# A fused scan, expert and gated-MLP kernel: three small matmul groups go by output rows on column tiles of the array

## Chip, cores and metric

One core of a Trainium2 chip. The metric is the device time of one execution in microseconds; the kernel before takes 1447.45 us (median of three runs, 1446.87 to 1448.59).

## What is computed

Three layers in a row, all in float32. A gated linear scan over 768 positions for 4 batches and 8 heads of 48 elements; then a soft mixture of 4 experts with 1024 hidden units; then a layer that multiplies two projections and sends them through two more matrices.

```python
# scan, for each batch and head (q, k, v, f_logit: 4 x 8 x 768 x 48)
f = 1 / (1 + np.exp(-f_logit))
for t in range(S):
    state = f[:, :, t, :, None] * state + einsum('bhd,bhe->bhde', k[:, :, t], v[:, :, t])
    y[:, :, t] = einsum('bhd,bhde->bhe', q[:, :, t], state)
# experts: x is y as 3072 x 384
p = domain_probs / (domain_probs.sum(-1, keepdims=True) + 1e-9)
for e in range(4):
    out += p[:, e:e+1] * (np.maximum(x @ w1[e], 0) @ w2[e])
# last layer
result = ((out @ m2w1) * (out @ m2w2)) @ w3 @ w_out
```

## The kernel before, in words

A list of stages (`schedule`, line 36) is written out once, and every engine walks through it in the same order and runs its own part of each stage; semaphores join the engines. So the order on each engine is fixed.

The scan works on 16 pairs of heads (4 batches, 4 pairs each), one pair after the other, in eleven stages each: `qk_scale`, seven `level` stages, `k_turn`, `update`, `y`. The 768 positions are six chunks of 128. A pair of heads lies on 112 partitions: 48 rows of one head, a gap to row 64, 48 rows of the other. The `level` stages build the 128x128 score blocks inside each chunk, by blocks of 1, 2, 4, ... 64 positions. For the first six levels the matmuls (line 578) already go by halves of the output rows: 64 columns of weights for output rows 0 to 63, then 64 for rows 64 to 127, with 64 moving columns each; the seventh level (line 569) uses 128 columns of weights. After each level VectorE scales q and k (lines 836, 838) and copies the scores out of PSUM under a mask (line 857).

`k_turn` transposes k by chunk (line 589). `update` (line 600) multiplies k and v of five chunks: weights of 128 rows and 112 columns, 96 moving columns. VectorE makes the running states of it (lines 867 and 873). `y` (lines 610 to 622) makes the outputs, in two PSUM banks of three chunks each. For every chunk but the first there is one matmul of q with the state (line 616: 112 rows, 128 columns of weights, 96 moving columns), and for every chunk two of the scores with v, one for each head (line 620: 128 rows, 128 columns of weights, 48 moving columns). GpSimd then scales v in place by the diagonal (line 1012), and VectorE adds the bank to it (line 883). `turn` (line 628) transposes the finished y to x.

The operands of all these matmuls are plain float32, and each one appears in the trace as two passes, that is two weight loads (PEld LDWEIGHTS) and two MATMULs: the 10 passes of line 600 in one `update` are its five matmuls.

The expert and MLP part (`first`, `second`) runs in 320 steps for a batch, group, half of the positions and tile of hidden units. A step of the experts has 9 matmuls into `hps` and 9 into `acc`, all written by the helper `products` (lines 454 to 457), with operands split into a high and a low float32r part and 384 moving columns; each is one pass. GpSimd makes the low part of the weights (line 1019), VectorE that of h (line 938). The scan of batch 0 comes first, with the product of w3 and w_out as filling work on TensorE; the scan of each later batch runs one stage per expert step of the batch before it, so that its TensorE work stands between steps of 18 matmuls.

Of the kernel before, what the change touches and what calls it, by code (L numbers as in the profile page):

```python
# [12 lines left out]
P = 128  # L13
LEVELS = [1, 2, 4, 8, 16, 32, 64]
NL = len(LEVELS)
HALF = P // 2
SPLITS = 4
WEIGHT_STEP = 2
LOAD_AHEAD = 2
# [16 lines left out]
def schedule(B, PAIRS, CH, KT, NTB, FT, E):  # L36
# [5 lines left out]
    def add(stage, *args):  # L42
        plan.append((stage, args))
# [64 lines left out]
    def weights_first():  # L108
        add("wout_load")
        yield  # L110
        yield
        for piece in range(SPLITS):
            add("wout_split", piece)
# [15 lines left out]
        yield  # L129
        for piece in range(SPLITS):  # L130
            add("half_split", 0, 0, 0, piece)
# [50 lines left out]
    for t in range(len(steps) + LAG):  # L182
# [28 lines left out]
        if t < len(steps):  # L211
# [3 lines left out]
            if (g, s) == (E - 1, FT + LAG):  # L215
                add("split_x2", b, 0)
            if s < SPLITS:
                add("half_split", b, g, 1, s)
            if nb < B:
                if s in (3, 4):  # L220
                    add("half_load", nb, ng, 0, "ab"[s - 3])
                if s >= per_group - SPLITS:
                    add("half_split", nb, ng, 0, s - (per_group - SPLITS))
                if s == per_group - 3:
# [8 lines left out]
def build(nc, qT, kT, fT, q_nat, k_nat, v_nat, probs, w1, w2, m2w1, m2w2, w3T, w_out, masks_in, ident_in, own_head_in, outT):  # L233
    B, H, D, S = qT.shape
# [4 lines left out]
    ROWS = 64 + D  # L239
# [11 lines left out]
    UD = 2 * D  # L251
    assert D == 48 and H * D == DM and W_A == W_B and S % P == 0 and CH % NTB == 0 and TB <= 512
    SPLIT_W = W_ALL // SPLITS
    plan, steps = schedule(B, PAIRS, CH, KT, NTB, FT, E)
# [4 lines left out]
    with ExitStack() as ctx:  # L259

        def sb(name, shape, dt=F32):
            return ctx.enter_context(nc.sbuf_tensor(name, shape, dt))
# [11 lines left out]
        table_probe = sb("table_probe", [P, 1])  # L274
        masks = sb("masks", [P, sum(HALF // s for s in LEVELS)], I32)
        probs_sb = sb("probs_sb", [P, N // P, E])
# [6 lines left out]
        kT_sb = [sb(f"kT{i}", [P, CH - 1, ROWS]) for i in range(2)]  # L283
# [6 lines left out]
        vy_sb = sb("vy_sb", [P, CH, DM])  # L290
# [30 lines left out]
        bank_of, bank_user_before, hps_user = {}, {}, {}  # L321
# [115 lines left out]
        def wait_bank(eng, use):  # L437

            before = bank_user_before[use] if use in bank_user_before else use
            if before is None:  # L440
                return
            kind, *args = before
            if kind == "level":
                eng.wait_ge(selected.sem, selected.at(*args))
            elif kind == "k_turn":
                eng.wait_ge(kT_copied.sem, kT_copied.at(*args))
            elif kind == "update":
                eng.wait_ge(state_done.sem, state_done.at(args[0], 0))
            elif kind == "y":
                eng.wait_ge(y_added.sem, y_added.at(*args))  # L450
            else:
                eng.wait_ge(x_lo_made.sem, x_lo_made.at(*args))

        def products(eng, bank, l_hi, l_lo, r_hi, r_lo, start, stop):
            eng.matmul(bank, l_hi, r_hi, start=start, stop=False)  # L455
            eng.matmul(bank, l_hi, r_lo, start=False, stop=False)  # L456
            return eng.matmul(bank, l_lo, r_hi, start=False, stop=stop)  # L457
# [91 lines left out]
        def tensor_program(pe):  # L549
            for stage, args in plan:  # L550
                if stage == "level":
                    n, li = args
# [11 lines left out]
                    for c in range(CH):  # L564
                        j = c % HC
                        bank = bank_of["level", n, li, c // HC]
                        if size == HALF:
                            out = bank[:, j * P:(j + 1) * P].rearrange("p (t m i) -> p t m i", t=2, i=size)
                            mm = pe.matmul(out, K[0:ROWS, c * P:(c + 1) * P], right[:, :, c, :, 1, :], start=True, stop=True)
                            continue  # L570


                        blocks = HALF // size // 2
                        for half in range(2):
                            rows, ms = slice(half * HALF, (half + 1) * HALF), slice(half * blocks, (half + 1) * blocks)
                            out = bank[rows, j * P:(j + 1) * P].rearrange("p (t m i) -> p t m i", t=2, i=size)[:, :, ms, :]
                            keys = K[0:ROWS, c * P + half * HALF:c * P + (half + 1) * HALF]
                            mm = pe.matmul(out, keys, right[:, :, c, ms, 1, :], start=True, stop=True)  # L578
                    mm.then_inc(level_done.sem, 1)
                elif stage == "k_turn":  # L580
                    n, = args
# [10 lines left out]
                elif stage == "update":  # L592
                    n, = args
                    b, hp = divmod(n, PAIRS)
# [2 lines left out]
                        pe.wait_ge(v_loaded.sem, v_loaded.at(b))  # L597
                    wait_bank(pe, ("update", n))
                    for c in range(CH - 1):
                        mm = pe.matmul(bank_of["update", n][0:ROWS, c * UD:(c + 1) * UD], kT_sb[n % 2][:, c, :],  # L600
                                       vy_sb[:, c, hp * UD:(hp + 1) * UD], start=True, stop=True)
                    mm.then_inc(update_done.sem, 1)
                elif stage == "y":
                    n, = args
                    b, hp = divmod(n, PAIRS)
                    sc, state, q_b = scores[n % 2], states[n % 2], q_both[n % 2]
# [3 lines left out]
                    for t in range(2):  # L610
                        wait_bank(pe, ("y", n, t))
                        bank = bank_of["y", n, t]
                        for j in range(HC):
                            c = t * HC + j
                            if c:
                                pe.matmul(bank[:, j * UD:(j + 1) * UD], q_b[0:ROWS, c - 1, :], state[0:ROWS, c - 1, :],  # L616
                                          start=True, stop=False)
                            for a in range(2):
                                vc = slice((2 * hp + a) * D, (2 * hp + a + 1) * D)
                                mm = pe.matmul(bank[:, (2 * j + a) * D:(2 * j + a + 1) * D], sc[:, c, a, :], vy_sb[:, c, vc],  # L620
                                               start=c == 0, stop=c == 0 or a == 1)
                        mm.then_inc(y_done.sem, 1)
                elif stage == "turn":
                    b, kt, tb = args
# [6 lines left out]
                elif stage == "w34_product":  # L631
                    ft, part = args
                    (wo_hi, wo_lo), (w3_hi, w3_lo) = wr
                    bank = acc[ft % KT][:, 0:DM]
# [4 lines left out]
                    for k in range(part * FT // 2, (part + 1) * FT // 2):  # L639
                        lc, rc = ft % 3 * F + k * P, k * DM  # L640
                        mm = products(pe, bank, w3_hi[:, lc:lc + P], w3_lo[:, lc:lc + P],
                                      wo_hi[:, rc:rc + DM], wo_lo[:, rc:rc + DM], k == 0, k == FT - 1)
                    if part:
                        mm.then_inc(w34_done.sem, 1)
                elif stage == "first":
# [5 lines left out]
                    for which in range(1 if g < E else 2):  # L651
# [16 lines left out]
                        for k in range(KT):  # L668
                            if ft == 0 and g == 0:
                                pe.wait_ge(x_lo_made.sem, x_lo_made.at(b, k, tb))  # L670
                            if ft == 0 and g == E and which == 0:
                                pe.wait_ge(x2_lo_made.sem, x2_lo_made.at(b, tb, k))
                            wc = which * W_A + k * FH * P + fl * P
                            mm = products(pe, hps[bank_no][:, 0:TB], hi[:, wc:wc + P], lo[:, wc:wc + P],
                                          xh[:, k, cols], xl[:, k, cols], k == 0, k == KT - 1)
# [4 lines left out]
                elif stage == "second":  # L680
# [7 lines left out]
                    for m in range(KT):  # L688
# [14 lines left out]
                        mm = products(pe, acc[m][:, 0:TB], w_hi, w_lo, hi[:, :], lo[:, :], ft == 0, ft == FT - 1)  # L703
# [91 lines left out]
        def vector_program(dve):  # L795
            for stage, args in plan:
# [26 lines left out]
                elif stage == "level":  # L823
# [16 lines left out]

                    mb = HALF // hb
                    at_mask = sum(HALF // s for s in LEVELS[:li])
# [203 lines left out]
        @block.tensor  # L1046
        def _(eng):
            tensor_program(eng)
# [28 lines left out]
```

## Time and profile before

| | us |
|---|---|
| median of three runs | 1447.45 |
| the profiled execution, device time | 1446.87 |
| its span, first to last instruction | 1445.0 |
| TensorE matmuls busy in it | 1369.8 (95%) |
| VectorE busy | 719.0 (50%) |
| GpSimd busy | 496.4 (34%) |
| ScalarE busy | 365.4 (25%) |

The span and the device time of the profiled execution differ by 1.9 us. A busy share of TensorE is the union of matmuls whose ends are modelled and which overlap one another, so what a matmul costs is read from the distance between the starts of neighbours, not from its own duration. Weight loads (PEld) run beside matmuls.

### The profile page before, as it was taken

What the parts mean: (1) busy time and instruction counts of PE and PEld (TensorE: products, weight loads), DVE (VectorE), ACT (ScalarE), POOL (GpSimd) and SP (SyncE); (2) the same over time, 40 slices, a digit from 0 to 9 for tenths busy, and PEclk for the clock granted to TensorE, in tenths of its full rate; (3) what the DMA queues carried; (4) which work ended last, traced back from release to release, by engine and by line L of the source; (5) the groups of instructions that cost most, each with busy time, mean ns of one, the idle gap of its engine ahead of it and who ended that gap; (6) DMA issues with size and microseconds to landing.
All of it is one profiled execution on the core that took longest, in us unless ns stands there. A gap on an engine that the chain in (4) does not pass through costs nothing.

```text
span 1445.0 us, 23603 instructions
## 1 busy us (share of the span) xinstructions
PE 1369.8 (95%) x9880; PEld 1332.8 (92%) x9880; DVE 719.0 (50%) x1190; ACT 365.4 (25%) x662; POOL 496.4 (34%) x420
## 2 busy tenths in 40 slices
PE   3778899999999999999999999999999999999998
PEld 2778799989999899999999989998999999999998
DVE  8997765763333567665233377667223222222222
ACT  1112222212232312121333312121223223223321
POOL 3312433444340425262441243253523134234310
PEclk9999999999999999999999999999999999999999
DMA  7421623031120533130311252211212032123100
GB/s 192 127 72 45 202 67 102 25 100 41 59 88 17 173 91 93 32 114 11 99 44 44 72 184 69 80 45 56 72 49 66 18 115 84 38 76 99 44 1 33
DMA packets 68361, 109.80 MB, mean 76 GB/s; under 512 B 5152, under 2 KB 43168, under 8 KB 68256
## 3 DMA queue, kind: packets, MB, share of 16 engines
q1 hardware_dynamic: 68256, 108.30, 24.8%
q8 instruction: 78, 1.28, 0.4%
q14 instruction: 27, 0.22, 0.0%
HBM read 103.51 MB, written 4.77 MB: 75 GB/s over the span
## 4 chain that ended last, share of the span: by engine, by line
PE 76%; DVE 9%; DMA 5%; POOL 5%; issue 2%; SPq 2%; ACT 1%; POOLq 0%; DVEq 0%; ACTq 0%
PE hps L455 13%; PE hps L457 12%; PE hps L456 12%; PE acc L455 10%; PE acc L457 10%; PE acc L456 10%; DMA kn_sb<-k_nat 5%; PE ring L578 2%; PE ring L620 2%; DVE scores L857 2%; POOL w_half_lo L1019 2%; DVE qqk_sb L836 2%; PE ring L616 1%; POOL qn_sb L987 1%; DVE qqk_sb L838 1%
## 5 line engine op out<-in xcount | busy, mean ns | idle before, releaser
L1019 POOL TENSOR_TENSOR w_half_lo<-raw,w_half_hi 128x768 fp32r<-128x768 f32 x156 | 291.3, 1871 | 368.9 <-ACT w_half_hi L750 368.8
L455 PE MATMUL hps<-x_hi,w_half_hi 128*128 128x384 f32 x1152 | 401.0, 348 | 8.6 <-POOL w_half_lo L1019 3.2
L457 PE MATMUL hps<-x_hi,w_half_lo 128*128 128x384 f32 x1152 | 387.2, 336 | 0.0
L456 PE MATMUL hps<-x_lo,w_half_hi 128*128 128x384 f32 x1152 | 387.1, 336 | 0.0
L776 ACT ACTIVATE h_hi<-hps 128x384 fp32r<-128x384 f32 x256 | 126.0, 492 | 726.8 <-PE hps L457 726.8
L938 DVE SCALAR_TENSOR_TENSOR h_lo<-hps,h_hi 128x384 fp32r<-128x384 f32 x256 | 141.6, 555 | 242.3 <-ACT h_hi L776 242.3
L457 PE MATMUL acc<-h_hi,w_half_lo 128*128 128x384 f32 x768 | 257.1, 335 | 0.0
L455 PE MATMUL acc<-h_hi,w_half_hi 128*128 128x384 f32 x768 | 256.7, 334 | 0.0
L456 PE MATMUL acc<-h_lo,w_half_hi 128*128 128x384 f32 x768 | 256.7, 334 | 0.0
L455 PEld LDWEIGHTS hps<-x_hi,w_half_hi 128*128 128x128 f32 x1152 | 217.1, 188 | 17.5 <-issue 7.9
L456 PEld LDWEIGHTS hps<-x_lo,w_half_hi 128*128 128x128 f32 x1152 | 217.3, 189 | 0.0
L457 PEld LDWEIGHTS hps<-x_hi,w_half_lo 128*128 128x128 f32 x1152 | 217.1, 188 | 0.0
L836 DVE TENSOR_TENSOR qqk_sb<-qqk_sb,f_sb 112x768 f32<-112x768 f32 x105 | 124.3, 1184 | 62.7 <-PE ring L578 48.1
L455 PEld LDWEIGHTS acc<-h_hi,w_half_hi 128*128 128x128 f32 x768 | 144.4, 188 | 0.0
L457 PEld LDWEIGHTS acc<-h_hi,w_half_lo 128*128 128x128 f32 x768 | 144.3, 188 | 0.0
L456 PEld LDWEIGHTS acc<-h_lo,w_half_hi 128*128 128x128 f32 x768 | 144.3, 188 | 0.0
L932 DVE TENSOR_TENSOR h_f<-hps,a_sb 128x384 f32<-128x384 f32 x64 | 35.7, 557 | 196.2 <-PE hps L457 172.1
L750 ACT CAST w_half_hi<-raw 128x768 fp32r<-128x768 f32 x160 | 132.1, 828 | 0.7 <-DMA raw<-w 0.7
L857 DVE COPY_PREDICATED scores<-masks,ring 128x384 f32<-128x384 int32 x202 | 129.8, 703 | 0.0
L578 PEld LDWEIGHTS ring<-qqk_sb 112*64 112x64 f32 x2004 | 70.5, 144 | 64.1 <-issue 29.4
L1026 POOL TENSOR_TENSOR x_acc<-weighted,x_acc 128x384 f32<-128x384 f32 x72 | 78.9, 1125 | 134.1 <-DVE weighted L974 134.1
L578 PE MATMUL ring<-qqk_sb 112*64 112x64 f32 x2004 | 82.2, 233 | 43.6 <-DVE scores L857 23.1
(107 smaller groups left out, 1325.2 us busy)
## 6 DMA issues: line engine op xcount, KB each, us to landing
raw<-w SPq DMA_DIRECT2D x64, 768.0 KB, 4.5
raw<-m2w SPq DMA_DIRECT2D x16, 768.0 KB, 4.5
p_bc<-probs_dram SPq DMA_DIRECT2D x16, 384.0 KB, 3.7
vy_sb<-v_nat SPq DMA_DIRECT2D x4, 1152.0 KB, 10.7
qn_sb<-q_nat SPq DMA_DIRECT2D x24, 192.0 KB, 2.4
kn_sb<-k_nat SPq DMA_DIRECT2D x24, 192.0 KB, 2.6
outT<-x_acc SPq DMA_DIRECT2D x8, 576.0 KB, 3.2
f_sb<-fT SPq DMA_DIRECT2D x30, 144.0 KB, 3.1
```

The lines of the kernel that those rows point to most:

```text
L455: eng.matmul(bank, l_hi, r_hi, start=start, stop=False)
L456: eng.matmul(bank, l_hi, r_lo, start=False, stop=False)
L457: return eng.matmul(bank, l_lo, r_hi, start=False, stop=stop)
L578: mm = pe.matmul(out, keys, right[:, :, c, ms, 1, :], start=True, stop=True)
L750: act.copy(wr[half][0][:, cols], raw[:, cols]).then_inc(w_hi_made.sem, 1)
L776: act.activation(h_hi[:, :], hps[t % 2][:, 0:TB], ACT.Relu).then_inc(h_hi_made.sem, 1)
L836: dve.tensor_tensor(v[:, 0:2, :, 1, :], v[:, 0:2, :, 1, :], left.unsqueeze(1).to_broadcast([ROWS, 2, m, hb]), ALU.mult)
L857: dve.copy_predicated(out, mask, data).then_inc(selected.sem, 1)
L932: dve.tensor_tensor(hf, hps[1][:, 0:TB], a, ALU.mult).then_inc(ab_done.sem, 1)
L938: dve.scalar_tensor_tensor(lo[:, :], hps[t % 2][:, 0:TB], 0.0, hi[:, :].bitcast(F32), ALU.max, ALU.subtract).then_inc(h_lo_made.sem, 1)
L1019: pool.tensor_tensor(lo[:, cols], raw[:, cols], hi[:, cols].bitcast(F32), ALU.subtract).then_inc(w_lo_made.sem, 1)
L1026: pool.tensor_tensor(xa, weighted[:, m, :], xa, ALU.add).then_inc(summed.sem, 1)
```

## The change

The matmuls of `update` and `y` keep their operands, their number of moving columns and their PSUM places, but each is cut by output rows, and each part is put on its own column tile of the array. One matmul of line 600 becomes two (output rows 0 to 63, weights of 64 columns; rows 64 to 111, weights of 48). One matmul of line 616 or 620 becomes four of 32 output rows, with 32 columns of weights each. The parts of one matmul follow each other in the instruction stream. Semaphores, waits and the order of the stages stay.

```diff
+QUARTERS = [slice(r, r + 32) for r in range(0, P, 32)]
...
                     for c in range(CH - 1):
-                        mm = pe.matmul(bank_of["update", n][0:ROWS, c * UD:(c + 1) * UD], kT_sb[n % 2][:, c, :],
-                                       vy_sb[:, c, hp * UD:(hp + 1) * UD], start=True, stop=True)
+                        for r in (slice(0, HALF), slice(HALF, ROWS)):
+                            mm = pe.matmul(bank_of["update", n][r, c * UD:(c + 1) * UD], kT_sb[n % 2][:, c, r],
+                                           vy_sb[:, c, hp * UD:(hp + 1) * UD], start=True, stop=True,
+                                           tile_position=(0, r.start))
...
                             if c:
-                                pe.matmul(bank[:, j * UD:(j + 1) * UD], q_b[0:ROWS, c - 1, :], state[0:ROWS, c - 1, :],
-                                          start=True, stop=False)
+                                for r in QUARTERS:
+                                    pe.matmul(bank[r, j * UD:(j + 1) * UD], q_b[0:ROWS, c - 1, r], state[0:ROWS, c - 1, :],
+                                              start=True, stop=False, tile_position=(0, r.start))
                             for a in range(2):
                                 vc = slice((2 * hp + a) * D, (2 * hp + a + 1) * D)
-                                mm = pe.matmul(bank[:, (2 * j + a) * D:(2 * j + a + 1) * D], sc[:, c, a, :], vy_sb[:, c, vc],
-                                               start=c == 0, stop=c == 0 or a == 1)
+                                for r in QUARTERS:
+                                    mm = pe.matmul(bank[r, (2 * j + a) * D:(2 * j + a + 1) * D], sc[:, c, a, r], vy_sb[:, c, vc],
+                                                   start=c == 0, stop=c == 0 or a == 1, tile_position=(0, r.start))
```

## Rows read from the trace of the kernel before

**Rows 1.** The page: busy time by engine, and the chain that ended last.

```profile
PE 1369.8 (95%) x9880; PEld 1332.8 (92%) x9880; DVE 719.0 (50%) x1190; ACT 365.4 (25%) x662; POOL 496.4 (34%) x420
...
PE 76%; DVE 9%; DMA 5%; POOL 5%; issue 2%; SPq 2%; ACT 1%; POOLq 0%; DVEq 0%; ACTq 0%
```

**Rows 2.** Busy time by stretch: window, its length, PE, PEld, DVE, ACT, POOL.

```profile
150.00:330.00 180.00, 172.56 (x1480) 164.17 (x1481) 124.90 (x193) 37.46 (x68) 72.85 (x68) 0.99 0.31 91
330.00:490.00 160.00, 159.29 (x942) 158.48 (x941) 49.75 (x94) 50.72 (x94) 53.45 (x37) 1.00 0.17 55
```

**Rows 3.** What TensorE waited for after 150 us: total us, times, longest.

```profile
PE ring L578 <- DVE scores L857: 14.0, 15, 2.7
PE ring L578 <- DVE qqk_sb L820: 4.3, 3, 4.0
PE hps L455 <- POOL w_half_lo L1019: 3.2, 8, 0.9
```

**Rows 4.** A group of TensorE instructions by line and shape: count, busy us, mean ns.

```profile
L620 PE MATMUL ring<-vy_sb,scores 128*128 128x48 f32 x336 | 47.5, 264 | 0.1
```

**Rows 5.** TensorE timeline around one y stage: start us, duration us, what, count.

```profile
193.80 0.34 PE L457 MATMUL acc<-h_hi,w_half_lo 128*128 128x384 f32 x1
...
194.35 0.43 PE L616 MATMUL ring<-state,q_both 112*128 112x96 f32 x2
...
195.02 0.43 PE L616 MATMUL ring<-state,q_both 112*128 112x96 f32 x2
...
197.94 0.34 PE L456 MATMUL hps<-x_lo,w_half_hi 128*128 128x384 f32 x1
```

**Rows 6.** TensorE timeline around one update stage.

```profile
189.65 0.33 PE L457 MATMUL acc<-h_hi,w_half_lo 128*128 128x384 f32 x1
189.82 1.13 PE L600 MATMUL ring<-vy_sb,kT 128*112 128x96 f32 x10
...
190.99 0.34 PE L456 MATMUL hps<-x_lo,w_half_hi 128*128 128x384 f32 x1
191.17 0.33 PE L457 MATMUL hps<-x_hi,w_half_lo 128*128 128x384 f32 x1
```

**Rows 7.** TensorE timeline around one level stage, which already goes by halves.

```profile
203.86 0.34 PE L457 MATMUL acc<-h_hi,w_half_lo 128*128 128x384 f32 x1
204.13 0.92 PE L578 MATMUL ring<-qqk_sb 112*64 112x64 f32 x24
...
205.26 0.34 PE L456 MATMUL hps<-x_lo,w_half_hi 128*128 128x384 f32 x1
```

**Rows 8.** The same level's start, windows ending at 204.14, 204.28 and 204.33 us.

```profile
204.13 0.28 PE L578 MATMUL ring<-qqk_sb 112*64 112x64 f32 x2
...
204.13 0.34 PE L578 MATMUL ring<-qqk_sb 112*64 112x64 f32 x4
...
204.13 0.40 PE L578 MATMUL ring<-qqk_sb 112*64 112x64 f32 x6
```

**Rows 9.** Timeline of one k_turn's transposes: in a window ending at 185.80, and whole.

```profile
185.65 0.36 PE L589 MATMUL ring<-ident,qqk_sb 112*128 112x112 f32 x2
...
185.65 0.64 PE L589 MATMUL ring<-ident,qqk_sb 112*128 112x112 f32 x5
```

**Rows 10.** VectorE and GpSimd from that update to after that y; idle time before.

```profile
190.99 0.66 DVE L867 TENSOR_TENSOR state<-ring,own_head 112x480 f32<-112x480 f32 x1 [0.41 <-PE ring L600]
191.68 1.39 DVE L873 SCALAR_TENSOR_TENSOR state<-state,f_sb 112x96 f32<-112x96 f32 x4
...
197.94 0.68 POOL L1012 TENSOR_TENSOR vy_sb<-vy_sb,diag 128x288 f32<-128x288 f32 x1 [1.34 <-PE ring L620]
...
198.72 0.46 DVE L883 TENSOR_TENSOR vy_sb<-ring,vy_sb 128x288 f32<-128x288 f32 x1 [1.55 <-POOL vy_sb L1012]
199.10 0.55 DVE L938 SCALAR_TENSOR_TENSOR h_lo<-hps,h_hi 128x384 fp32r<-128x384 f32 x1
```

**Rows 11.** What VectorE waited for from 55 to 150 us.

```profile
DVE vy_sb L883 <- POOL vy_sb L1012: 7.7, 6, 2.4
```

## The prediction, made before the changed kernel ran

> **What bounds the kernel now.** I read the busy times first. TensorE has matmuls in 95% of the span, VectorE is next with 50%, and TensorE holds 76% of the chain that ended last [rows 1]. An average over stages can mislead, so the stretches come next: from 330 to 490 us TensorE is busy 159.29 of 160 us, and from 150 to 330, where scan stages stand between the expert steps, 172.56 of 180 [rows 2]. Third, what it waits for: after 150 us all its waits are small, the largest being 14.0 us in 15 waits of a level for VectorE's masked copy [rows 3]. No wait is for y or the update. So from 150 us on, time taken off TensorE's stream comes off the end, and time added to it is added. Before 150 us the scan of batch 0 runs nearly alone, and there a y can matter in another way: VectorE's add waits for GpSimd, which waits for y, 7.7 us in six waits [rows 11].
>
> Next, what the three groups cost [rows 4]. A mean of 264 ns for a pass of y is not its price, since passes overlap; the price is the distance of starts. A chunk of y (two passes of line 616, four of line 620) goes from 194.35 to 195.02, 0.67 us or 111 ns a pass, although line 616 moves 96 columns and line 620 only 48 [rows 5]. Moving columns do not set that pace; the 128 columns of weights, common to both, can. The whole y, from the last expert matmul before it (193.80) to the second after it (197.94), takes 4.14 us; without it these two would be two plain steps of 0.17 to 0.18 us apart [rows 5, 6], so y costs 3.79 us for its 34 passes (4 for the first chunk, 6 for each of five). Update in the same way: 189.65 to 190.99, less 0.35, is 0.99 us for 10 passes [rows 6].
>
> **What the trace says of column tiles.** The levels already use two. One level has 24 passes, and costs 203.86 to 205.26 less 0.35, that is 1.05 us [rows 7]. Its start shows how they run: at 204.13 one MATMUL starts, and in a window that ends at 204.14 there are two, so they start within some 10 ns of each other; both together last 0.28 us, and then each 0.06 us brings two more, 0.28, 0.34, 0.40 [rows 8]; the whole is 0.92 = 0.28 + 11 x 0.058 [rows 7]. So there are 12 slots of 58 ns with two passes in each, 0.70 us, and 1.05 - 0.70 = 0.35 us is lost on entering and leaving the tiles. I take 0.35 us for every change from whole array to tiles and back.
>
> TensorEngine Tiling (Array Packing) of the Trainium skill, section Tiling Modes (Key Properties), says that a change of tiling mode drains the engine; the 0.35 us agrees, and without it the sum below would be 11 us better.
>
> What sets 58 ns, 64 columns of weights or 64 moving columns, these rows can't tell. Moving columns cost something in float32: the transposes of k move 112, and three more of them take 0.64 - 0.36 = 0.28 us, 93 ns each, 0.83 ns a column [rows 9]. That is near 58/64 = 0.91 ns. So I price a pass on a tile by its moving columns at 0.91 ns: 44 ns for 48, 87 for 96; a load of 32 columns would be 29 ns and lies beside.
>
> **The change part by part.**
>
> y. 34 passes become 136, 34 on each of four tiles. If the four run beside one another as the two of a level do, the first chunk takes 4 x 44 = 0.17 us and each other chunk 2 x 87 + 4 x 44 = 0.35, so 1.92 in all, 2.27 with the 0.35 for entering and leaving. Against 3.79 that saves 1.52 us. Bounds: with loads alone setting the pace (29 ns), 34 x 0.029 + 0.35 = 1.34, a saving of 2.45; with only two passes at a time, as much as any row shows, 2 x 1.92 + 0.35 = 4.19, a loss of 0.40. I take four: two streams side by side cost each other nothing in the level.
>
> Update. 10 passes become 20, 10 on each of two tiles, with 96 moving columns still: 10 x 0.087 + 0.35 = 1.22 against 0.99, a loss of 0.23. (If 64 columns of weights set the pace: 0.58 + 0.35 = 0.93, a gain of 0.06.) Here the tiles halve the weight columns but not the moving ones, so almost nothing is won and the two switches are paid. VectorE stands in front of its state step and waits 0.41 us for update [rows 10]; it would wait 0.23 longer, but y reads the states only after 18 more matmuls, about 3.1 us; the state step with its four sums ends at 193.07 [rows 10] and y starts after 193.80, so 0.7 us of cover remains. Were it gone, 0.23 us more would be added a pair.
>
> What follows y. GpSimd's product and VectorE's add come after each bank: for the second, the product from 197.94 and the add from 198.72, with GpSimd idle 1.34 and VectorE 1.55 us before, and then h_lo from 199.10 [rows 10]. These start when a bank of y ends, so they move forward with it; h_lo is next needed by the step after next, one step (about 3.1 us) after y's end. The two banks would come 1 us apart rather than 2; product (0.68 us) and add (0.46 us) still fit in between. No wait, DMA or queue is moved, so nothing else is priced.
>
> Sum. 1.52 - 0.23 = 1.29 us a pair, 16 pairs, 20.6 us. All are counted: in batch 0 VectorE waits behind y [rows 11], so an earlier y moves what follows. Against the profiled execution, 1446.87 us (span 1445.0 and 1.9 around it), that is 1426.3; the median shown lies 0.6 us higher, so 1427.
>
> **The rivals.**
>
> Two at a time. A matmul's two passes share a tile and stand next to each other in the stream, and so do the eight passes of its four parts. If a second pass that must wait holds back all that comes after it, the parts overlap only end to start: each part then costs one pass time, a chunk 4 x (87 + 2 x 44) = 0.70 us, y 4.19, which is slower than before by 0.40. With update's 0.23 that is 0.63 x 16 = 10 us, 1457. It decides from the point where fewer than 2.4 tiles work on average (one after the other the passes of y take 7.7 us; update's loss leaves 3.79 - 0.23 - 0.35 = 3.2 for them). Against it: in strict order the level's first slot would hold one pass and there would be 13 slots, 0.28 + 12 x 0.058 = 0.98 us, and the row says 0.92 with two at once [rows 7, 8]. For it: to fill four tiles the engine must reach past six held-back instructions at once, in the level past two.
>
> TensorE: Matmul & The Clock Gate of the Trainium skill, Part 3 (The mechanism), says that MATMULs start and end in strict program order, which would lead here; the level's pairs speak against it for the two passes of a float32 matmul.
>
> A limit on dispatch. The densest stream in the trace is 24 passes in 0.70 us, 29 ns each. If that is a limit of the engine's front and not of the tiles, y takes 136 x 0.029 + 0.35 = 4.3 us, 0.5 more than now, and the kernel 1459. Against it, two MATMULs start within some 10 ns [rows 8].
>
> The same page, Part 1, names a floor of about 25 ns from start to start however few columns move; by it y would be 136 x 0.025 + 0.35 = 3.75 us, with update a loss of 0.2 us a pair and 1450. The two starts within 10 ns speak against it across tiles.
>
> Part of the way. Three tiles at a time give y 2.9 us and 1437; four with batch 0 left out, because VectorE sets its pace there, 12 x 1.29 = 15 us and 1431.
>
> Loads set the pace. The two lower bounds give 2.51 x 16 = 40 us, 1407.
>
> The change doesn't do what it says: the tiles run one after the other. Then y is 40 x 0.087 + 96 x 0.044 + 0.35 = 8.1 us, update 2.1, and the kernel 1532; the level's pairs speak against it.
>
> **How the numbers follow.** Four tiles at a time 0.60; part of the way 0.14; loads set the pace 0.05; two at a time or a limit on dispatch 0.18; tiles one after the other 0.02; 0.01 for a balance near zero. The likeliest gives 1427. The range 1412 to 1458 leaves out the case of loads, the serial case and some of the dispatch limit. A measurement here can tell about 0.2% from no change, 2.9 us: faster 0.79, the same 0.03, slower 0.18.
>
> **What would show it.** Right: a chunk of y after the change is 0.35 us from start to start, with four MATMULs of line 616's successor starting together; the whole y, measured between the same expert matmuls, is 2.3 us and update 1.2. A chunk of 0.70 us means two at a time; steady distances of 29 ns mean dispatch; 0.17 us a chunk means loads. If y shrinks and the end doesn't move, new waits of the levels for VectorE or of line 455 for line 1019 must have grown beyond the 14.0 and 3.2 us of now. The weakest step is the leap from two tiles to four.

## The result, and the profile after

The changed kernel takes 1430.06 us (median of 4 runs, 1429.30 to 1431.78), beside 1447.16 us for the kernel before in the same comparison: a ratio of 0.9878 (95% interval 0.9863 to 0.9893). 1427 had been predicted. The profiled execution after took 1429.30 us with a span of 1427.5.

The page of after, busy time by engine, its instruction queue, and the chain that ended last, which answer [rows 1]:

```profile
PE 1349.9 (95%) x11672; PEld 1302.2 (91%) x11672; DVE 718.8 (50%) x1190; ACT 365.0 (26%) x662; POOL 497.6 (35%) x420
...
q8 instruction: 92, 1.51, 0.4%
...
PE 75%; DVE 10%; DMA 5%; POOL 4%; issue 3%; SPq 1%; ACT 1%; POOLq 0%; DVEq 0%; ACTq 0%
```

TensorE's busy time fell by 19.9 us and it is still what the end follows. "issue", time for which the profile shows no reason, rose from 2% to 3% of the chain; that will matter.

TensorE's timeline around one y and one update, and the group of the scores by line and shape, which answer [rows 4 to 6] (line 626 is the scores with v, 621 q with the state, 602 the update):

```profile
191.09 0.34 PE L458 MATMUL acc<-h_hi,w_half_lo 128*128 128x384 f32 x1
191.36 0.38 PE L626 MATMUL ring<-vy_sb,scores 128*32 128x48 f32 x16
191.56 0.35 PE L621 MATMUL ring<-state,q_both 112*32 112x96 f32 x8
191.72 0.35 PE L626 MATMUL ring<-vy_sb,scores 128*32 128x48 f32 x16
191.89 0.35 PE L621 MATMUL ring<-state,q_both 112*32 112x96 f32 x8
...
193.64 0.34 PE L457 MATMUL hps<-x_lo,w_half_hi 128*128 128x384 f32 x1
```

```profile
186.77 0.34 PE L458 MATMUL acc<-h_hi,w_half_lo 128*128 128x384 f32 x1
187.04 1.04 PE L602 MATMUL ring<-vy_sb,kT 128*64 128x96 f32 x20
...
188.29 0.34 PE L457 MATMUL hps<-x_lo,w_half_hi 128*128 128x384 f32 x1
```

```profile
L626 PE MATMUL ring<-vy_sb,scores 128*32 128x48 f32 x1344 | 29.2, 206 | 0.8 <-issue 0.8
```

Measured between the same expert matmuls as in the prediction, y is 193.64 - 191.09 - 0.35 = 2.20 us, and the update 188.29 - 186.77 - 0.35 = 1.17. A chunk is 191.89 - 191.56 = 0.33 us, 0.34 over all five. The mean of a group is again no price: 206 ns for a pass whose tile takes a new one every 42.5 ns (four passes of line 626 on each tile in 0.17 us).

The waits of TensorE after 150 us, which answer [rows 3]; nothing new waits there but "issue", twice:

```profile
PE ring L579 <- DVE scores L863: 13.1, 16, 2.2
PE hps L456 <- POOL w_half_lo L1025: 3.2, 8, 0.9
...
PE ring L626 <- issue: 0.8, 1, 0.8
PE hps L456 <- issue: 0.4, 1, 0.4
PE ring L579 <- DVE qqk_sb L826: 0.3, 2, 0.2
```

Of the 4.3 us that the last of these had before, 4.0 were one wait of the first level of batch 1. It has not gone: it now ends at 148.75 us, ahead of the window, and comes back below.

### The profile page after: what moved, and what is told of

Its sections match the earlier page's. It is cut to its first block, busy times and chain, and to the rows that moved or that the text cites. A ratio compares the mean times of both kernels' runs of the same rounds, so it can differ in the third digit from the quotient of the medians.

```text
span 1427.5 us, 27187 instructions
## 1 busy us (share of the span) xinstructions
PE 1349.9 (95%) x11672; PEld 1302.2 (91%) x11672; DVE 718.8 (50%) x1190; ACT 365.0 (26%) x662; POOL 497.6 (35%) x420
## 4 chain that ended last, share of the span: by engine, by line
PE 75%; DVE 10%; DMA 5%; POOL 4%; issue 3%; SPq 1%; ACT 1%; POOLq 0%; DVEq 0%; ACTq 0%
PE hps L456 13%; PE hps L458 12%; PE hps L457 12%; PE acc L456 10%; PE acc L458 10%; PE acc L457 10%; DMA kn_sb<-k_nat 4%; DVE scores L863 3%; PE ring L579 3%; DVE qqk_sb L842 2%; POOL w_half_lo L1025 2%; DVE qqk_sb L844 1%; PE ring L626 1%; POOL qn_sb L993 1%; PE ring L602 1%
```

## The experiments

By the trace, every y of batches 1 to 3 but one takes 2.20 us (3.80 before) and every update 1.17 (0.99 before): 1.60 - 0.18 = 1.42 us a pair, 22.7 for 16 pairs. The span fell by only 17.5. Four runs take the change apart, two ask about a stop, four about how the tiles work, two go further. All ratios are to the kernel before, run beside them.

**The parts.** y alone by quarters, update as before (the update's lines of the diff undone):

> Only y goes by quarters of the output rows; update is one matmul a chunk again, on the whole array. Theory (update's tiles cost more for entering and leaving, 0.33 us, than they save): an update takes 1.00 us from neighbour to neighbour instead of the 1.17 of the changed kernel, 0.18 x 16 = 2.8 us, so 1427 us, 20 us under the kernel before. Rival (update's loss is hidden behind VectorE's state step or other waits): 1430 us, as with both.

Measured: 1430.83 us (1429.68 to 1433.20), ratio 0.9887 (0.9874 to 0.9900), no better than the whole change, though its update is back at 0.99. That is the rival's time, but not the rival's reason. Where the 2.8 us went is seen in four y of batch 2, of which this is the first, from TensorE's timeline:

```profile
523.74 0.38 PE L624 MATMUL ring<-vy_sb,scores 128*32 128x48 f32 x16
...
525.46 0.34 PE L624 MATMUL ring<-vy_sb,scores 128*32 128x48 f32 x14
526.76 0.27 PE L624 MATMUL ring<-vy_sb,scores 128*32 128x48 f32 x2 [0.96 <-issue]
```

Fourteen of the last sixteen passes run, then TensorE stands for 0.96 us with nothing awaited, then come the last two. The four y took 3.29 to 4.57 us, 6.0 us too long together.

Update alone by halves, y as before:

> Only update goes by halves of the rows; y is as in the kernel before. Theory: update costs 0.18 us more in each of 16 pairs and nothing hides it, so 1450 us, 2.8 us over the kernel before. Rival (hidden): no difference from before.

Measured: 1451.42 us (1449.88 to 1453.56), ratio 1.0028 (1.0017 to 1.0039). This half of the change is a loss of 3.9 us, with 2.8 by its price.

The whole change in batches 1 to 3 only (`for r in QUARTERS if b else [slice(0, P)]`, the update likewise), and then in batch 0 only (`if not b`):

> Both edits only in the scans of batches 1 to 3, which stand between expert steps; batch 0 is as before. Theory (of batch 0's 4 x 1.42 = 5.7 us only some 2 us reach the end, the rest going to new waits of the transposes for y's sum and to stretches at the lower clock): 1447.2 - 12 x 1.42 = 1430.2, hardly any slower than with all. Rival (all 16 count alike, and what is missing lies in the later batches): the changed kernel's time plus 5 us, about 1435.

> Both edits only in the scan of batch 0. Theory (the gain of batch 0 is mostly given back): 0 to 2 us under the kernel before, about 1446. Rival (all 16 count alike): 4 x 1.42 = 5.7 us under it, 1441.5.

Measured: 1430.13 us (1427.93 to 1432.49), ratio 0.9881 (0.9866 to 0.9895), for the late batches, and 1444.97 (1441.81 to 1447.55), ratio 0.9983 (0.9975 to 0.9992), for batch 0. The late pairs bring what their price says, 12 x 1.42 = 17.0 us. Batch 0 brings about 2.5 of its 5.7, a little more than the theory's 0 to 2. The two don't add up, since the whole change (1430.06) is no faster than the late pairs alone; the spread of the third run, 4.6 us, leaves open why.

**The stop.** Counting every instruction that the trace has on TensorE's queue (loads, passes and the waits for semaphores, in the order of their starts), the stopped y of the changed kernel, the four above and one in the third run all stop at an instruction whose number leaves remainder 193 by 256. The page's instruction queue has 92 packets; in the kernel before it had 78:

```profile
q8 instruction: 78, 1.28, 0.4%
```

The change adds 2 x (11,672 - 9,880) = 3,584 loads and passes, that is 14 x 256, and 14 packets: 256 instructions to a packet. A y now has 272 instructions and runs them in 1.87 us. To test whether it runs out of instructions, the kernel of the first run got six dummy matmuls at the head of TensorE's program, where it idles:

```
         def tensor_program(pe):
+            pe.wait_ge(banks_zeroed.sem, 1)
+            pe.wait_ge(scores_zeroed.sem, 1)
+            for _ in range(6):
+                pe.matmul(ring[0][:, 0:D], scores[0][:, 0, 0, :], scores[0][:, 0, 0, 0:D], start=True, stop=True)
```

> y in quarters, the update as before the change (the kernel of e1_y_only), and in addition six matmuls of zeros by zeros, 48 columns each, on TensorE before its first level, while it waits for the first pair's operands; they shift every later TensorE instruction by 25 places in its instruction stream. In e1_y_only four of the sixteen y (batch 2: at 523.74, 571.02, 618.76 and 669.58 us) took 3.30 to 4.58 us instead of 2.20; each stopped at an instruction whose number in the stream leaves the remainder 193 by 256, and the only other such stops (one y of the changed kernel, one of e3_late_only) stopped at the same remainder. Theory, instruction supply (the stream is fetched in blocks of 256, and a y of 272 instructions that crosses two block ends in 1.9 us overtakes the fetch): no y starts in the bad window any more, all sixteen take 2.20 us, the 6.0 us come back: 1425 us (1423.5 to 1426.5). Rival, the stops belong to these places for another reason (a transfer, an engine's wait): the same four y stop, 1430.8 us.

Measured: 1424.33 us (1424.07 to 1426.73), ratio 0.9846 (0.9832 to 0.9859). The same work with added instructions is 6.5 us faster; three of the four y now run through, the second like this:

```profile
569.70 0.38 PE L628 MATMUL ring<-vy_sb,scores 128*32 128x48 f32 x16
...
571.42 0.35 PE L628 MATMUL ring<-vy_sb,scores 128*32 128x48 f32 x16
571.70 0.44 PE L456 MATMUL hps<-x_hi,w_half_hi 128*128 128x384 f32 x1
```

Of the four, the one at 522.99 still lost 0.68 us, and so did one of batch 0 (0.78): "no y stops" was too much. Of the 6.5 us, 6.0 - 0.68 = 5.3 are stops that these four no longer have; 1.2 us more were there by the first late y (191.05 against 192.22 us), where no stop accounts for them. The changed kernel, moved so that other y fall into the bad place (four dummies):

> The changed kernel with four matmuls of zeros by zeros on TensorE before its first level, which shift every later TensorE instruction by 17 places. The one y that stopped in the changed kernel (238.28 us, the sixth) leaves the bad window, and three others enter it: the fourth, the fifth and the twelfth. Theory, instruction supply: the sixth y takes 2.20 us, the twelfth takes over 3 us, and so do the fourth and the fifth, if nothing else holds them; time 1430 to 1432 us. Rival, the stop belongs to its place: the sixth y still takes 3.2 us and the twelfth 2.20.

Measured: one time of 1432.70 us. The sixth y takes 2.20, and the three named ones 3.63, 2.78 and 2.84: all three stop, two of them for less than "over 3 us" says. The twelfth:

```profile
671.33 0.38 PE L630 MATMUL ring<-vy_sb,scores 128*32 128x48 f32 x16
...
673.06 0.33 PE L630 MATMUL ring<-vy_sb,scores 128*32 128x48 f32 x11
673.76 0.28 PE L630 MATMUL ring<-vy_sb,scores 128*32 128x48 f32 x5 [0.37 <-issue]
```

Both runs show the stop moving with the instructions' numbers and not staying at its place. The kernel before has no such stop. Over the seven kernels whose late y go by quarters at full width, one after the other in turn (after, the first, third, fifth and sixth run, and the last two below), by the number of y's first instruction, remainder by 256:

```
first instruction of y    y    stopped inside (all at remainder 193)
181 to 206               12    12
207 to 235               21     6
11 to 171, 246 to 254    75     0
```

A y that starts at 181 to 206 crosses one block's end on the way in or just before, and needs the next block before its own end: 1.6 to 1.8 us. That block came later: in the changed kernel a packet was issued at 238.65 us and the stopped y went on at 241.08, 2.43 us after, and in all 18 stops of the table y went on 2.3 to 3.0 us after the last packet was issued. Shorter stops behind a y, in the next expert matmuls, came at the same remainder (two in the changed kernel, at 194.54 and 623.52 us).

**How the tiles work.** Halves of 64 rows instead of quarters in y (`for r in (slice(0, HALF), slice(HALF, P))`):

> The changed kernel with the y of each pair by halves of its rows (64) on two column tiles instead of quarters (32) on four; the update as in the change. Half as many matmuls, and each loads weights of 64 columns before its 96 or 48 moving columns. Theory, weight load and columns add up on each tile (a pass is set by the longer of its own load and its columns): the 48-column passes are set by the load of 64 weights at about 58 ns, the 96-column passes by their columns at 85 ns, a chunk of y takes 0.40 us instead of 0.34, y 2.57 instead of 2.20, and 16 times 0.37 is 6 us: 1436 us. Rival, only the moving columns count on either tiling, with each of the two tiles taking every other row half: then a chunk costs twice 4 x 42.5 / 2, which is the same 0.34, and the time stays at 1430.

Measured: 1432.65 us (1432.05 to 1433.18), ratio 0.9899 (0.9886 to 0.9913).

```profile
192.35 0.39 PE L626 MATMUL ring<-vy_sb,scores 128*64 128x48 f32 x8
...
192.75 0.39 PE L626 MATMUL ring<-vy_sb,scores 128*64 128x48 f32 x8
```

A chunk is 0.40 us and y 2.57, to the hundredth what loads of 64 weights at 58 ns give (4 x 58 + 2 x 85 ns a chunk). The time came out 3 us under the 1436 named. No y of this kernel stopped (68 passes of y, 136 instructions), the changed kernel lost 1.8 us to stops in its trace, and batch 0 doesn't pay in full: 1430.1 - 1.8 + 12 x 0.37 = 1432.7, an estimate that leaves out the clock.

Quarters with the loop over them outermost in each bank (`for r in QUARTERS:` above `for j in range(HC):`), so that neighbours go to one tile:

> The changed kernel with the loop over the row quarters of y outermost in each bank: all passes of the first quarter, then all of the second, so that neighbouring matmuls go to the same column tile 12 to 16 passes long. The work and the number of instructions are the same. Theory A, TensorE starts matmuls in stream order, and a matmul to a busy tile holds up those behind it: little overlaps but the ends, y takes 4 tiles x 1.87 = 7.5 us plus 0.33, about 7.8 us, and 16 x 5.6 = 90 us go: about 1520 us. Theory B, TensorE reaches some passes ahead and overlaps two neighbouring quarters at their border: y 4 to 7 us. Theory C, each tile has a queue of its own that holds a quarter's passes: y 2.2 us as in the change, 1430.

Measured: one time of 1496.41 us.

```profile
207.23 0.34 PE L458 MATMUL acc<-h_hi,w_half_lo 128*128 128x384 f32 x1
...
210.32 0.21 PE L628 MATMUL ring<-vy_sb,scores 128*32 128x48 f32 x1
210.33 0.27 PE L624 MATMUL ring<-state,q_both 112*32 112x96 f32 x1
210.37 0.25 PE L628 MATMUL ring<-vy_sb,scores 128*32 128x48 f32 x2
...
210.45 0.40 PE L628 MATMUL ring<-vy_sb,scores 128*32 128x48 f32 x5
...
214.36 0.34 PE L457 MATMUL hps<-x_lo,w_half_hi 128*128 128x384 f32 x1
```

A y takes 214.36 - 207.23 - 0.35 = 6.78 us. One tile after the other would be 4 x 1.87 + 0.33 = 7.81. The 1.03 us between lies in seven borders of two quarters, 0.15 us each, three to four passes of 42.5 ns. So theory B: the tiles do not have queues that hold a quarter's work; what makes them run together is that the stream deals to them in turn. The lines show a border: the first pass of line 624 at 210.33 belongs to the new quarter, and three of the four last passes of the old one (line 628: two at 210.37 and the first at 210.45), which stand before it in the stream, start after it. A reach of three passes is also just what four tiles need, if the two passes of a matmul stand next to each other in the stream, as the prediction takes it; that they do, no run shows.

Half of y's columns left out:

> The changed kernel, which leaves out half of the columns of y: every matmul of y computes only the first half of its columns (48 instead of 96 for the product with the state, 24 instead of 48 for the scores); the number of matmuls and of weight loads is the same. Theory, only moving columns count while a tile's next weights load beside the matmul before: a chunk of y goes from 0.34 to 0.17 us and y from 2.20 to 0.93 + 0.33 = 1.27 us (1418 us). Rival, a pass can't be shorter than its own load of 32 weights: the halves take about 58 ns for a load of 64 (if e7_y_halves shows that), which makes 29 ns for one of 32, and the 24-column passes stay at 29 ns: chunk 0.20, y 1.45 us (1420 us). Rival, instructions: 136 matmuls and 136 loads at 7 ns each, as four start in the changed kernel, make 1.90 us: y stays at 2.2 us (1430 us).

Measured: one time of 1424.90 us, in which two y stopped as well (0.8 us in batch 0, 1.6 us at 239.64); the others of the late batches take 194.92 - 193.01 - 0.35 = 1.56 us, between the two rivals 1.27 and 1.45 on one side and 2.2 on the other. Instructions thus can come at least at 272 in 1.24 us, 4.6 ns each, against the third rival's 7. Whether loads of 32 weights (some 34 ns a pass of 24 columns, from (1.24 - 5 x 0.085) / 24) or the 4.6 ns themselves are the limit stays open; for the 48 columns of the change neither is.

q with the state by halves and the scores by quarters:

> The changed kernel with the product of q with the state by halves of 64 rows on two column tiles, and the scores by quarters of 32 rows on four, within every chunk, so that the width of the tile changes twice a chunk (20 changes in a y). The moving columns on each tile are the same as in the change; the loads of 64 weights (58 ns, by e7_y_halves) are shorter than the 85 ns of 96 columns. Theory, a change of the tiles' width makes TensorE finish what is on it, as on entering the tiles (0.33 us for entering and leaving, so about 0.16 a change): y goes from 2.20 to about 5.4 us, 1480 us. Rival, it costs nothing between two ways of dividing the array: 2.20 us, 1430 us. Third, only the columns that two tiles share make them wait for one another: 0.05 to 0.09 us a change, 3.2 to 4 us, 1445 to 1460 us.

Measured: one time of 1444.09 us.

```profile
193.07 0.39 PE L621 MATMUL ring<-state,q_both 112*64 112x96 f32 x4
...
193.69 0.39 PE L621 MATMUL ring<-state,q_both 112*64 112x96 f32 x4
```

A chunk takes 0.62 us instead of 0.34, so a change from halves to quarters or back costs 0.14 us. The expectation counted 20 changes in a y; there are 10 (two in each of five chunks), and 10 x 0.142 = 1.42 us is just what y grew by, 3.62 against 2.20. The price of the theory (0.16) was near, its count wrong; the third rival named the right length of y, 3.2 to 4 us, but by the wrong count too, at 0.05 to 0.09 us a change.

**Further.** Update by quarters, each tile with only its own head's 48 columns. The loop and its slices; the added waits and the wider zeroing, which the expectation names, are not shown:

```
-                        for r in (slice(0, HALF), slice(HALF, ROWS)):
-                            mm = pe.matmul(bank_of["update", n][r, c * UD:(c + 1) * UD], kT_sb[n % 2][:, c, r],
-                                           vy_sb[:, c, hp * UD:(hp + 1) * UD], start=True, stop=True,
+                        for r in [slice(s, min(s + 32, ROWS)) for s in range(0, ROWS, 32)]:
+                            a = r.start // HALF
+                            mm = pe.matmul(bank_of["update", n][r, c * UD + a * D:c * UD + (a + 1) * D], kT_sb[n % 2][:, c, r],
+                                           vy_sb[:, c, hp * UD + a * D:hp * UD + (a + 1) * D], start=True, stop=True,
...
```

> The changed kernel with two more edits. The update goes by quarters of its rows (32, 32, 32, 16) on four tiles, and each tile computes only the 48 columns of the head that its rows belong to; the other head's 48, which the mask of own heads sets to zero afterwards anyway, are no longer computed (the bank is zeroed once over 480 columns, so that what lies there is finite). And a few satisfied waits in front of the levels of the first pair of batches 1, 2 and 3 shift the instructions by about 21 places each, so that no y of these batches starts in the bad window. Theory: an update has half the columns a tile, 0.42 + 0.33 = 0.75 us against 1.17 (and 0.997 before the change), which saves 0.42 in each of the 12 late ones, 5 us; the one stop of 1.0 us goes; 1422 to 1424 us against 1430.1, and 1 to 3 us below e5_y_shifted's 1424.3. Rival, the update has cover (VectorE multiplies its result by the mask, and the state is needed only by y): nothing but the stop is saved, 1429 us. Second rival, the waits on the path of TensorE cost what they save: 1426 to 1430 us.

Measured: 1426.47 us (1423.53 to 1428.13), ratio 0.9850 (0.9830 to 0.9871); 1422 to 1424 had been expected. The update costs 191.99 - 190.89 - 0.35 = 0.75 us, as worked out:

```profile
190.89 0.34 PE L458 MATMUL acc<-h_hi,w_half_lo 128*128 128x384 f32 x1
191.15 0.63 PE L605 MATMUL ring<-vy_sb,kT 128*32 128x48 f32 x40
...
191.99 0.34 PE L457 MATMUL hps<-x_lo,w_half_hi 128*128 128x384 f32 x1
```

But two late y started at 218 and 219 and stopped for 0.72 and 1.01 us, and one of batch 0 (at 196) for 2.4: the shift kept the late y clear of the table's first row, but not of its second. The update's saving does reach the end: from the first late update on, the span is 1426.3 - 191.1 = 1235.2 us against 1240.5 of the changed kernel, 5.3 less with 12 x 0.42 = 5.0 from the updates, while the part ahead got 4.1 longer. The four times all lie below the four of the change, though the two intervals touch; against the fifth run (0.9846, 0.9832 to 0.9859) nothing can be told.

The same with TensorE kept at work in the long wait of batch 1's first level; it has 10, 10 and 9 of the added waits in place of 12, 11 and 8, so its y start elsewhere in the blocks too:

```
+                    if (n, li) == (4, 0):
+                        wait_bank(pe, ("level", n, li, 0))
+                        for _ in range(18):
+                            pe.matmul(bank_of["level", n, li, 0][:, 0:P], ident[:, :], ident[:, :], start=True, stop=True)
```

> e11_update_own with eighteen matmuls of the identity by itself (128 columns, 0.22 us each) on TensorE in front of the first level of batch 1, where the changed kernel's TensorE waits 4.34 us for VectorE and then runs at a granted clock of 0.5 for 6.8 us (147.2 to 154.0 us). They write a bank that this level overwrites or masks, and fill 4.0 us of the wait. Theory, TensorE's clock falls after a stretch in which it had little to do: without the wait the low stretch at 147 us goes, some 5.2 us of work at half speed are done in half the time, 2.6 us saved: 1420 us if e11_update_own takes 1422.5. Rival, the low stretch has another cause, or the work beside it is not on the path: no difference. Second rival, the fillers run over the end of the wait and delay the level: 0.5 to 2 us slower.

Measured: 1425.65 us (1421.54 to 1427.17), ratio 0.9847 (0.9825 to 0.9869); the difference from the run before is within the spread, so the whole time shows no gain. In the traces the place of one is plain. Without the fillers the level and its successor, from TensorE's timeline of e11_update_own, and with them, from that of e12_own_filled:

```profile
153.27 1.55 PE L581 MATMUL ring<-qqk_sb 112*64 112x64 f32 x24 [3.99 <-DVE qqk_sb L829]
...
159.83 0.92 PE L581 MATMUL ring<-qqk_sb 112*64 112x64 f32 x24
```

```profile
148.35 4.18 PE L560 MATMUL ring<-ident 128*128 128x128 f32 x36
152.46 0.93 PE L585 MATMUL ring<-qqk_sb 112*64 112x64 f32 x24
156.64 0.92 PE L585 MATMUL ring<-qqk_sb 112*64 112x64 f32 x24
```

From one level to the next took 6.56 us and now 4.18, 2.4 less, and the granted clock of 148 to 160 us is 1.00 (it was 0.69 from 149 to 160). The first late update starts 3.1 us earlier (188.04 against 191.15), of which 0.8 were there before the level. This lead holds until one y, at 614.98, stops for 2.61 us, runs on at a granted clock of 0.50 (619.2 to 622.5 us) and so gives it back. Two other late y stopped too, for 0.7 and 1.1 us.

## Why the prediction was right, step by step

**What bounds.** TensorE's stream from 150 us on. Right: from the first late update to the end of the span it was 1445.0 - 189.8 = 1255.2 us and is 1427.5 - 187.0 = 1240.5, so 14.7 of the 17.5 us come from there.

**y on four tiles, 2.27 us; update 1.22.** Right: 2.20 and 1.17. A moving column costs 0.885 ns (85 ns for 96) where 0.91 had been taken, and entering and leaving the tiles 2.20 - 1.87 = 0.33 us where 0.35 had been. The leap from two tiles to four, the weakest step, held; the eighth run (quarters outermost) shows why it was a leap: it holds only for parts that alternate.

The drain on a change of tiling that TensorEngine Tiling (Array Packing) of the Trainium skill, section Tiling Modes (Key Properties), states is seen once more in the tenth run (halves and quarters mixed): 0.14 us for a change of tile width alone.

**Loads set the pace.** Wrong for quarters, right for halves of 48 columns, where the load of 64 (58 ns) is longer than the columns (42.5): the longer of the two sets a tile's pace.

**Two at a time, or a limit on dispatch.** Both wrong. Four MATMULs start within some 20 ns (two views of the same start, to 191.38 and 191.39 us):

```profile
191.36 0.24 PE L626 MATMUL ring<-vy_sb,scores 128*32 128x48 f32 x3
...
191.36 0.25 PE L626 MATMUL ring<-vy_sb,scores 128*32 128x48 f32 x4
```

So 29 ns was the pace of the level's tiles and no limit of the engine's front, and a second pass that must wait does not hold back all behind it: in the eighth run a pass went ahead of three. The 25 ns from start to start in TensorE: Matmul & The Clock Gate of the Trainium skill, Part 1, doesn't hold across tiles here.

**All sixteen pairs count.** This step failed. VectorE's wait behind y in batch 0, which [rows 11] showed as 7.7 us, did shrink, but other things came late. VectorE's waits from 55 to 150 us, then ScalarE's and TensorE's timelines at the end of batch 0:

```profile
DVE qqk_sb L826 <- ACT f_sb L725: 5.2, 1, 5.2
DVE vy_sb L889 <- POOL vy_sb L1018: 3.2, 5, 1.6
```

```profile
144.37 0.83 ACT L756 CAST w_half_hi<-raw 128x768 fp32r<-128x768 f32 x1 [1.88 <-DMA raw<-w]
145.10 0.84 ACT L725 ACTIVATE f_sb<-f_sb 112x768 f32<-112x768 f32 x1
```

```profile
148.75 1.55 PE L579 MATMUL ring<-qqk_sb 112*64 112x64 f32 x24 [4.34 <-DVE qqk_sb L826]
```

The first level of batch 1 waits for VectorE, which waits for ScalarE's sigmoid of f, which stands in ScalarE's queue behind a split of weights that waits for their transfer: 1.88 us now, 0.67 before. ScalarE's last split of x before it came 5.0 us earlier (138.87 against 143.87), the level 3.9 (148.75 against 152.69), the first late update 2.8 (187.04 against 189.82). The last loss, 1.1 us between level and update, is mostly the clock's: the lower clock lasts until 154.0 us, for 5.3 us from the level's start, and in the kernel before it lasted for 3.4 us (153.9 to 157.3); half of the difference is 0.9 us. The trace's windows, with the granted clock in the third column from the end:

```profile
72.00:110.00 38.00, 31.81 (x479) 28.80 (x478) 36.75 (x54) 6.00 (x10) 7.43 (x11) 0.91 0.28 68
110.00:150.00 40.00, 29.52 (x494) 27.02 (x492) 28.43 (x49) 11.27 (x21) 11.68 (x13) 0.88 0.38 117
...
149.00:154.00 5.00, 5.00 (x36) 4.88 (x35) 3.78 (x6) 0.48 (x2) 2.20 (x2) 0.50 1.07 326
```

From 149 to 154 us TensorE is busy all the time at the lower of its two levels (1.2 GHz), after a wait of 4.34 us (3.97 before); the level took 1.55 us there and took 0.92 before. In the two windows ahead the mean was 0.96 each before the change. Whether the shorter y causes that is not shown: the second run, with y as before, has 0.91 and 0.92 there, and the third, with batch 0 as before, 0.96 in both. The twelfth run (the wait filled) gets 2.4 us between this level and the next.

**What the prediction didn't have.** The stop for instructions: one y of the changed kernel at 238.28 us, 1.02 us, and the two stops behind other y at 194.54 and 623.52 us, 0.55 and 0.24 us longer than the usual step there. The first:

```profile
240.00 0.27 PE L626 MATMUL ring<-vy_sb,scores 128*32 128x48 f32 x8
241.08 0.29 PE L626 MATMUL ring<-vy_sb,scores 128*32 128x48 f32 x8 [0.82 <-issue]
```

And one stretch at half clock in batch 2, after a level's wait of 2.18 us:

```profile
633.84 0.93 PE L579 MATMUL ring<-qqk_sb 112*64 112x64 f32 x24 [2.18 <-DVE scores L863]
...
635.62 0.52 PE L458 MATMUL hps<-x_hi,w_half_lo 128*128 128x384 f32 x1
```

Eleven of its matmuls follow one another at 0.32 us instead of 0.175, 1.6 us. For the late part this makes 17.0 - 1.8 - 1.6 = 13.6 against 14.7 measured. The rest is in the levels: by the starts of the same expert matmuls in both traces, the late steps with a level in them are 1.1 us shorter in all. So 1427 was met within 3 us by a sum that was 16 x 0.13 = 2.1 us too careful on the tiles (1.42 us a pair, not 1.29) and 22.7 - 17.5 = 5.2 us too generous on what reaches the end; that the first took 2.1 off the second was luck.

## What to carry to other kernels

Before a matmul is cut into column tiles, write down for one tile the longer of its load and its moving columns, times the passes it gets, plus 0.33 us for entering and leaving: y gained since its 128 weights set its pace and its 48 columns didn't, the update lost since its columns were not cut. Order the stream so that neighbours go to different tiles, and keep one tile width inside a stage. Then count instructions: a burst of 272 in 1.9 us can run out of them, and where a burst starts in the stream is then worth as much as a part of the change: 5.3 us of stops gone with six dummy matmuls.

## What the runs showed of the hardware that was not expected

- TensorE's instructions come in packets of 256; in all 18 stops inside a y, which came at one remainder, y went on 2.3 to 3.0 us after a packet was issued. Where the issue falls varies (in the changed kernel's trace from 3.4 us before a block's end to 6.2 us after it), which fits starts at 207 to 235 stopping 6 times in 21.
- A pass started ahead of three passes of another tile that stand before it in the stream, and at none of the borders ahead of more: with the quarters outermost y took 6.78 us.
- Two tile widths within one stage cost 0.14 us a change, 1.42 us in a y of 2.20.
- The granted clock fell to the lower level after waits of 4.3 and of 2.2 us and stayed there for a while with TensorE busy throughout; in the kernel before it stayed at 1.00 after a wait of 2.7 us (at 506.39), so the length of the wait alone doesn't tell. With eighteen matmuls of the identity in the wait of 4 us it was 1.00.
